# Level masks and identity addition of every unit on VectorE in place of GpSimd

### What does this kernel compute?

```python
for t in range(S):
    kt, vt, bt = (k_n[:, :, t], v[:, :, t], beta[:, :, t, None])
    y[:, :, t] = np.einsum('bhd,bhde->bhe', q[:, :, t], state)
    v_old = np.einsum('bhde,bhd->bhe', state, kt)
    state = state + bt[:, :, :, None] * np.einsum('bhd,bhe->bhde', kt, vt - v_old)
...
x = _moe_ref(...)    # xn = x / rms * g;  (silu(xn @ w_gate) * (xn @ w_val)) @ w_out
return _moe2_ref(...)  # h = x @ w_in;  (h * tanh(softplus(h))) @ w_out
```

### Which lines change?

Units 3 to 23 take the path that units 1 and 2 had: VectorE makes the six mask products at the places of `DVE_MASKS_AFTER`, and adds the identity into `Tt` behind the eviction of P1. GpSimd keeps mask 1a of unit 0 and its other work (powers, `kc`, `kc_lo`, `kq_lo`, `S_lo`).

```diff
 MASKED = 5
-DVE_UNITS = 3
+DVE_UNITS = 24
 FIRST_MASKS_AFTER = {"GA3": ["1b", "2"], "T2": ["3"], "Z2": ["4"], "Z3": ["5"]}
 DVE_MASKS_AFTER = {"Z4": ["1a"], "Z5": ["1b", "2"], "T6": ["3"], "Z6": ["4"], "P3": ["5"]}
 MASKS_AFTER = {"GA1": ["1a"], "GA3": ["1b", "2"], "P2": ["3"], "T2": ["4"], "P3": ["5"]}
```

### What does the profiler show before the change?

One profiled execution on the slowest core, in us unless ns is written; L12 is line 12 of the kernel. 1 busy time (PEld: TensorE's weight loads), 2 busy tenths in 40 slices (PEclk: granted clock), 3 DMA queues, 4 the chain that ended last, 5 costly groups with the idle time before them and its releaser, 6 DMA issues.

```text
span 1108.5 us, 36371 instructions
## 1 busy us (share of the span) xinstructions
PE 1068.2 (96%) x15964; PEld 830.0 (75%) x15964; DVE 552.8 (50%) x1041; ACT 631.1 (57%) x1217; POOL 417.8 (38%) x295
## 2 busy tenths in 40 slices
PE   3679999999999999999999999999999999999998
PEld 1458999999999999999999999964444444444443
DVE  7888666666666666666666653453221212212211
ACT  5877677777777777777777765464332323333322
POOL 4126766666666666666666650000000000000000
PEclk9889999999999999999999999999999999999999
DMA  4331111111111111111111000440100000010000
GB/s 144 96 107 42 32 31 32 31 31 31 31 32 31 31 32 31 32 32 32 31 32 32 17 18 10 157 145 8 45 13 29 29 24 34 1 58 1 28 2 29
DMA packets 40364, 44.47 MB, mean 40 GB/s; under 512 B 6032, under 2 KB 34320, under 8 KB 39824
## 3 DMA queue, kind: packets, MB, share of 16 engines
q1 hardware_dynamic: 40208, 42.15, 12.7%
HBM read 32.70 MB, written 9.44 MB: 38 GB/s over the span
## 4 chain that ended last, share of the span: by engine, by line
PE 91%; DVE 2%; issue 2%; ACT 2%; POOL 2%; DMA 0%; SPq 0%; DVEq 0%; ACTq 0%; POOLq 0%
PE bank L1370 25%; PE bank L1410 17%; PE bank L1425 16%; PE bank L1383 13%; PE bank L1250 3%; PE bank L1294 3%; PE bank L1278 3%; PE bank L1292 2%; PE bank L1334 1%; PE bank L1330 1%; PE bank L1341 1%; PE bank L1311 1%; PE bank L1230 1%; POOL Noff L700 1%; PE bank L1321 1%
## 5 line engine op out<-in xcount | busy, mean ns | idle before, releaser
L700 POOL TENSOR_TENSOR Noff<-NA_hi,const 128x1024 f16<-128x1024 f16 (+1 forms) x127 | 228.2, 1811 | 109.5 <-ACT NA_hi L756 109.5
L1181 DVE TENSOR_TENSOR g_lo<-gg,g_hi 128x512 f16<-128x512 f32 x96 | 66.4, 692 | 258.7 <-ACT gg L923 258.6
L920 ACT ACTIVATE g_hi<-bank 128x512 f16<-128x512 f32 x96 | 57.3, 597 | 234.9 <-PE bank L1410 234.9
L1370 PE MATMUL bank<-xT_hi,wg_hi 128*128 128x128 f16 x864 | 157.8, 219 | 0.0
L1370 PE MATMUL bank<-xT_lo,wg_hi 128*128 128x128 f16 x864 | 157.6, 219 | 0.0
L1370 PE MATMUL bank<-xT_hi,wg_lo 128*128 128x128 f16 x864 | 157.6, 219 | 0.0
L1370 PE MATMUL bank<-xT_hi,wv_hi 128*128 128x128 f16 x864 | 156.3, 219 | 0.8 <-DVE hid_lo L1126 0.8
L1383 PE MATMUL bank<-hid_hi,wo_hi 128*128 128x128 f16 x864 | 156.3, 219 | 0.2 <-DVE hid_lo L1126 0.2
L1370 PE MATMUL bank<-xT_lo,wv_hi 128*128 128x128 f16 x864 | 156.3, 219 | 0.0
L1370 PE MATMUL bank<-xT_hi,wv_lo 128*128 128x128 f16 x864 | 156.2, 219 | 0.0
L1383 PE MATMUL bank<-hid_lo,wo_hi 128*128 128x128 f16 x864 | 156.1, 219 | 0.0
(11 more groups left out here) (157 smaller groups left out, 2959.1 us busy)
## 6 DMA issues: line engine op xcount, KB each, us to landing
stage<-w_out SPq DMA_DIRECT2D x7, 768.0 KB, 4.8
k_raw<-k_tok SPq DMA_DIRECT2D x24, 192.0 KB, 2.4
q_raw<-q_col SPq DMA_DIRECT2D x48, 96.0 KB, 2.9
v_raw<-v_tok SPq DMA_DIRECT2D x24, 192.0 KB, 2.8
x_col<-x2T SPq DMA_DIRECT2D x24, 192.0 KB, 2.1
xt<-x_col SPq DMA_DIRECT2D x6, 768.0 KB, 4.4
out_col<-ot SPq DMA_DIRECT2D x5, 768.0 KB, 3.5
stage<-w_in SPq DMA_DIRECT2D x3, 1024.0 KB, 5.2
```

The source lines that it names most:

```text
L700: nc.gpsimd.tensor_tensor(Noff[:, u.par, level % 2, hs, :], NA_hi[:, u.tri, hs, 0, :], mask, ALU.mult).then_inc(s_pm, 1)
L920: nc.scalar.activation(g_hi[:, x.f % 4, :], HB[x.f % 4][:, :], ACT.Mish, scale=1.0 / W_SCALE).then_inc(s_ghi, 1)
L1181: nc.vector.tensor_tensor(g_lo[:, x.f % 4, :], gg[:, x.f % 2, :], g_hi[:, x.f % 4, :], ALU.subtract).then_inc(s_glo, 1)
L1370: mm = nc.tensor.matmul(out[:, m * P:(m + 1) * P], w[:, k, f * P:(f + 1) * P], x[:, u.par, k, :], start=(k == 0 and i == 0), stop=(k == KT ...
```

### How long did it take before?

| | before |
|---|---|
| time, median of 3 | 1109.76 us (1109.13 to 1110.28) |
| the profiled execution's own time; its span | 1110.32 us; 1108.5 us |
| busy PE / DVE / ACT / POOL | 1068.2 / 552.8 / 631.1 / 417.8 us |
| POOL masks (line 700), 127 of them | 228.2 us, 1811 ns each |
| PE's share of the chain that ended last | 91% |

### What was expected?

The prediction took TensorE to bound the first phase: 21 stalls of 0.4 us make 8 us, less up to 1 us given back from GpSimd waits. It forecast 1116.5 us, between 1109.5 and 1125, with chance 0.72 of slower.

### Did it help?

New time over old: 1.0067, so slower.

| | before | after |
|---|---|---|
| time, median of 4 | 1109.47 us (1109.13 to 1110.28) | 1117.35 us (1116.85 to 1117.66) |
| ratio after / before | | 1.0067, 95% interval 1.0054 to 1.0080 |
| the profiled execution's own time; its span | 1110.32 us; 1108.5 us | 1116.85 us; 1115.0 us |
| last matmul of the last first-level product P1 starts at | 651.9 us | 658.4 us |

The kernel became 7.9 us slower. In the profiled executions the difference is 6.5 us, and all of it has arisen by the last P1: the second phase did not change.

A forecast was written before the change was run, and what follows sets the result against it.

The forecast's parts named there:

- about 1 us to be won from GpSimd's work: First phase, 100 to 640 us: TensorE waits for GpSimd only twice, 0.6 and 0.4 us, the most to be regained.
- fit on average: VectorE, units 3 on: some 4.6 us added to a unit of about 27 us, 62% to about 79% busy.
- the last low part of the Gram product: VectorE's operation at 400.85 to 401.53, ending its back-to-back work; mask 1b would come only behind it.
- a typical slot: One unit's slot in the steady first phase, where TensorE was expected to stall about 0.4 us.
- 0.7 us more work ahead of P1: Half masks 1a and 1b, about 0.35 us each back to back: 1b ends some 0.7 us after VectorE came free.
- 0.19 us of slack: From the end of the low Gram part at 401.53 to TensorE's start of the first-level product at 401.72.
- an earlier stall or a queue that runs ahead: Same slot: either can take up part of mask 1b's lateness, so a stall of about 0.4 us was expected.
- 21 equal waits of 0.4 us: Units from 3 on: 21 x 0.4 is 8 us lost, less up to 1 us given back.
- the other masks and the addition: Second half of the slot: VectorE waits for TensorE, 0.63 us before the Tm eviction, and can absorb them.
- The other side: Gaps ahead of mask 1b absorb the backlog, no stall, 1108.5 us; chances 0.05 faster, 0.23 within 0.2%.

### Why was the prediction right?

The main cause: TensorE, which sets the time in the first phase, waits about 0.4 us in five units of six for mask 1b, the second half of the level-1 mask. Its first-level product P1 reads this mask, and VectorE reaches it only 0.07 us before P1 is due. The one change that shows it leaves all of the work on VectorE and only puts this mask one step earlier in its queue: 1108.66 us in place of 1117.35 us.

- What bounds the kernel. The forecast said TensorE, with about 1 us to be won from GpSimd's work. That held. Both waits for GpSimd (0.6 and 0.4 us, at 111 and 100 us) went. In the run without a wait of P1, with masks 2 to 5 and the addition alone on VectorE, the slot that holds them (from P1 at 96.58 to P1 at 123.98 before) went from 27.40 to 26.73 us, so 0.67 us came back. With mask 1b moved earlier the kernel took 0.9988 (0.9978 to 0.9997) of the time of before, about 1.2 us less, but there the masks of units 1 and 2 stand earlier too.
- What moves. It said that VectorE would go from 62% to about 79% busy and that this would fit on average. Measured: 78.15 us of 100. With as much on VectorE, in the better order, there is no loss, so the load is not the cause.
- Where it bites. It named mask 1b, behind the last low part of the Gram product and late through mask 1a. The waits after name this place 16 times between 100 and 640 us, for 19 units. In the other three, the only ones in which VectorE clears the state in place of updating it, VectorE comes to mask 1b 0.37 us earlier against P1, which then waits only 0.03 us. The forecast spoke of a typical slot and did not work these three out. With the level-1 masks 1a and 1b alone left on GpSimd the loss went (1109.04 us). With mask 1a alone left there, 2.6 us of it went (1114.72 us).
- The size. It reckoned 0.7 us more work ahead of P1 against 0.19 us of slack, which leaves 0.5 us, and took 0.4 us as typical, since an earlier stall or a queue that runs ahead could absorb a part. The wait was 0.40 us. Mask 1a cost 0.33 us, of which a gap of 0.13 us ahead of the second Gram eviction took up some, and 0.20 us arrived. Mask 1b itself, until P1 started, cost 0.47 us, of which 0.07 us was slack. So the 0.4 us was right in size, but neither of the two reasons for the reduction was what acted: it was this gap, in a stretch that the forecast called free of idle time. The reduction was an allowance, not read from a row; the gap could have been read from the trace of before (0.61 us from the `kn` product to the next start, for a row of 0.56 us that costs 0.48 us when work follows at once).
- The sum. It took 21 equal waits of 0.4 us, 8 us, less up to 1 us given back. The traces add up otherwise. P1 of unit 4 starts at 123.98 us before and after, so what the early slots lose and what the vanished waits give back cancel. From there to the last P1 (651.68 before, 658.19 after) come 15 slots with 0.41 us more, three with 0.04 us and the last with 0.20 us, 6.5 us together, as much as the profiled executions differ. The forecast of 1116.5 us missed the 1117.35 us measured by 0.85 us; that it came so near is in part luck, as the count of 21 was too high, and the early part was not worked out.
- The rest. It said that the other masks and the addition fall where VectorE has time. They did: with them alone on VectorE the time was that of before. Not foreseen was that one of the whole masks there takes 1.23 us beside GpSimd, not 0.68 us, after the whole change too. It stayed off the path: VectorE sat idle for 0.67 us behind it.
- The other side, that gaps ahead of mask 1b would absorb the backlog and the kernel end at 1108.5 us, did not come about: the gap was 0.13 us, and in most units 0.40 us was still missing.

### What carries over to other kernels?

An engine at 78% can hold up one at 100% if one short operation stands in the wrong place of an in-order queue: find the consumer's due time and the time at which the producer comes to that operation, and compare them per iteration. Mean load answers neither question. When work moves to an engine, place each piece by its deadline, the one that is needed first ahead of work that is needed later, here the low parts `hid_lo` and `NA_lo`; and look at what the engine that gave up the work still runs beside it.

### What did the runs show of the hardware?

A VectorE product of two 16-bit tiles in SBUF lost time when GpSimd ran an operation on SBUF tiles, and the other way round. With only the level-1 masks 1a and 1b on VectorE and the rest on GpSimd (1128.28 us), mask 1b took 0.82 us in place of 0.42 us, ending 0.28 us after GpSimd's mask did; GpSimd's own mask kept its 2.12 us. With masks 2 to 5 and the addition on VectorE and the level-1 masks on GpSimd (1109.04 us) both sides show it, in order of start:

```profile
402.85 0.92 POOL L712 TENSOR_TENSOR kc_lo<-kc,kc_hi 128x384 f16<-128x384 f32 x1
403.63 0.68 DVE L1022 TENSOR_TENSOR Noff<-NA_hi,const 128x1024 f16<-128x1024 f16 x1
...
405.04 0.92 POOL L729 TENSOR_TENSOR S_lo<-St,S_hi 128x384 f16<-128x384 f32 x1 [1.27 <-ACT S_hi L838]
405.27 1.23 DVE L1022 TENSOR_TENSOR Noff<-NA_hi,const 128x1024 f16<-128x1024 f16 x1
405.91 1.61 POOL L682 TENSOR_TENSOR kq_lo<-q_raw,kq_hi 128x512 f16<-128x512 f32 x1
```

The second mask, begun while `S_lo` ran, took 1.23 us where 0.68 us is its time alone: it ended at 406.50, 0.54 us after `S_lo` (405.96). GpSimd's next operation, `kq_lo`, took 1.61 us where it took 1.16 us before, and ended 1.02 us after the mask. In all three cases the part left after the other engine's end is the operation's time alone less 0.14 us (0.28 of 0.42, 0.54 of 0.68, 1.02 of 1.16). This fits an operation that can make its start but then waits until the other has finished. The first mask of the rows fits too: it began 0.14 us before `kc_lo` ended (403.77) and lost nothing. That it waits in this way is read from these ends and not shown further. VectorE's low part of the Gram product, which reads one operand from PSUM, kept its 0.68 us beside GpSimd's mask.

The Trainium skill, "SBUF — State Buffer", section "Who interferes with whom", states that a VectorE instruction with two SBUF inputs contends with a GpSimd instruction that reads SBUF. The same section of the Trainium skill states that a VectorE instruction with at most one SBUF input does not contend with GpSimd, outside the modes in which VectorE uses both of its ports for one tensor. The trace agrees: 0.82 against 0.42 us for the mask with two SBUF inputs, 0.68 us both ways for the low part. By that rule, with GpSimd's mask running beside mask 1b, the kernel with only the level-1 masks on VectorE had to lose more than the whole change, and it did: 1128.28 us against 1117.35 us.
